# An attention and feed-forward kernel in split float32: keys in chunks of 128, five weight chunks split early, and the splitting work dealt out anew

**Profiler page.** The page is one execution under the profiler, slowest core; times in us unless marked ns, Lnnn a source line. Parts: engine busy times, 40 slices in busy tenths (PEclk is TensorE's granted clock), DMA queues, the critical chain, the costliest instruction groups (busy, mean ns, idle before and its releaser), DMA issues.

```text
span 686.5 us, 9367 instructions
## 1 busy us (share of the span) xinstructions
PE 667.3 (97%) x3223; PEld 588.6 (86%) x3223; DVE 545.6 (79%) x876; ACT 473.7 (69%) x653; POOL 65.5 (10%) x99
## 2 busy tenths in 40 slices
PE   7999899999899999999999999999999999999997
PEld 5665798977889899999889999999999999999996
DVE  4898999999999999989899899999999885443000
ACT  6999699998988558888878657888888532331000
POOL 4423100011011000010111000001111100000000
PEclk9999999999999999999999999999999999999999
DMA  6355377787797759889766558889774527887663
GB/s 152 78 153 156 96 260 260 231 278 251 243 290 252 249 188 246 222 218 298 197 201 220 158 168 228 241 230 264 226 217 166 182 93 234 237 268 249 236 209 61
DMA packets 144575, 144.28 MB, mean 210 GB/s; under 512 B 93560, under 2 KB 118544, under 8 KB 138384
## 3 DMA queue, kind: packets, MB, share of 16 engines
q1 hardware_dynamic: 140368, 140.45, 68.2%
q0 software_dynamic: 2304, 2.89, 1.7%
q10 hardware_dynamic: 1856, 0.34, 0.3%
HBM read 112.90 MB, written 30.76 MB: 209 GB/s over the span
## 4 chain that ended last, share of the span: by engine, by line
PE 59%; issue 23%; DMA 9%; DVE 6%; ACT 2%; POOL 1%; SPq 0%; POOLq 0%; DVEq 0%; ACTq 0%
PE acc_ps L498 14%; PE acc_ps L499 14%; PE acc_ps L500 14%; PE o_ps L452 4%; DMA den_rows<-den_sb 4%; DMA recip_rows<-recip_compact 4%; PE s_ps L437 2%; PE s_ps L431 2%; PE o_ps L473 2%; PE o_ps L477 2%; DMA denom<-recip_rows 1%; POOL denom L1082 1%; DVE prob_lo L814 1%; DVE q_los L787 1%; DMA qk_nat<-in_k 1%
## 5 line engine op out<-in xcount | busy, mean ns | idle before, releaser
L498 PE MATMUL acc_ps<-x_hi,w_pair 128*128 128x448 f32 x379 | 139.4, 368 | 1.8 <-DVE e_sb L919 1.8
L498 PE MATMUL acc_ps<-g_hi,w_pair 128*128 128x448 f32 x384 | 140.7, 366 | 0.0
L499 PE MATMUL acc_ps<-g_lo,w_pair 128*128 128x448 f32 x384 | 140.5, 366 | 0.0
L500 PE MATMUL acc_ps<-g_hi,w_pair 128*128 128x448 f32 x384 | 140.2, 365 | 0.0
L499 PE MATMUL acc_ps<-x_lo,w_pair 128*128 128x448 f32 x379 | 138.7, 366 | 0.0
L500 PE MATMUL acc_ps<-x_hi,w_pair 128*128 128x448 f32 x379 | 138.5, 365 | 0.0
L661 ACT ACTIVATE prob<-s_ps,tanh_scale 112x896 f32<-112x896 f32 x78 | 78.3, 1004 | 22.8 <-PE s_ps L437 22.1
L664 ACT ACTIVATE prob<-prob,cap_sb 112x896 f32<-112x896 f32 x84 | 87.8, 1046 | 2.7
L717 ACT ACTIVATE e_sb<-acc_ps 128x448 f32<-128x448 f32 x64 | 34.6, 540 | 76.1 <-PE acc_ps L500 59.0
L814 DVE TENSOR_TENSOR prob_lo<-prob,prob_hi 112x896 fp32r<-112x896 f32 x72 | 78.0, 1084 | 1.6 <-ACT prob_hi L672 1.6
L498 PEld LDWEIGHTS acc_ps<-x_hi,w_pair 128*128 128x128 f32 x379 | 71.2, 188 | 9.3 <-DVE w_pair L939 2.9
(11 more groups left out here) (90 smaller groups left out, 1001.4 us busy)
## 6 DMA issues: line engine op xcount, KB each, us to landing
w_pair<-w_split SPq DMA_DIRECT2D x48, 768.0 KB, 5.5
w_pair<-w_split SPq DMA_DIRECT2D x36, 1024.0 KB, 5.3
w_split<-w_pair SPq DMA_DIRECT2D x16, 768.0 KB, 5.3
w_split<-w_pair SPq DMA_DIRECT2D x12, 1024.0 KB, 7.4
qk_nat<-in_q SPq DMA_DIRECT2D x72, 112.0 KB, 4.7
qk_nat<-in_k SPq DMA_DIRECT2D x70, 112.0 KB, 4.9
w_raw<-in_moe_w_in SPq DMA_DIRECT2D x16, 384.0 KB, 4.0
w_raw<-in_moe_w_out SPq DMA_DIRECT2D x12, 512.0 KB, 4.8
```

What stands on the lines that cost most here:

```text
L498: nc.tensor.matmul(acc[:, 0:S], wh, rows_hi(a), start=first and a == 0, stop=False)
L499: nc.tensor.matmul(acc[:, 0:S], wh, rows_lo(a), start=False, stop=False)
L500: last = nc.tensor.matmul(acc[:, 0:S], wl, rows_hi(a), start=False, stop=final and a == blocks[-1])
```

**Old kernel.**

| What | Value |
| --- | --- |
| Median of three runs | 690.65 us |
| Profiled execution, its own time | 688.34 us |
| Its span in the profile | 686.5 us |
| TensorE matmul busy | 667.3 us (97%) |
| VectorE busy | 545.6 us (79%) |
| ScalarE busy | 473.7 us (69%) |
| GpSimd busy | 65.5 us (10%) |
| TensorE busy from 80 to 240 us | 151.2 of 160 us |
| DMA engines' mean busy share, 100 to 300 us | 0.80 |
| Granted TensorE clock | 1.00 throughout |

**Reference program.**

```
q, k, v: (4, 12, 448, 64) float32; w_in: (768, 2048); w_out: (2048, 768); cap = 30
scores = q @ k.T / 8
scores = cap * tanh(scores / cap)
attn   = softmax(scores)
x      = (attn @ v), heads side by side          # (1792, 768)
h      = x @ w_in
g      = where(h > 0, h, exp(min(h, 0)) - 1)     # elu
out    = g @ w_out                               # (1792, 768)
```

**Change tried.** The keys are three chunks of 128 and one of 64. The last chunk's score rows 64 to 127 come from zero columns of `k_stack`. In `v_nat` the last 64 values stand twice (in batch 0 the second place is zero), and VectorE writes the low part of the last 64 keys' probabilities into rows 64 to 127 of the high part's tile, so that one product takes both; `prob_lo` has three chunks. Weight chunks 7, 11, 15 and 19 are loaded, split by GpSimd and stored to DRAM in batch 0, and chunk 3 is split by GpSimd at its end; the four are fetched again in the first feed-forward. ScalarE and VectorE make q's high and low parts for 64 partitions only from the second head of batch 1 on, and a transfer issued by GpSimd copies both to the other 64. ScalarE rounds the elu's result, and VectorE subtracts for its low part one task later. The last feed-forward keeps VectorE's rounding.

```diff
+EARLY = (7, 11, 15, 19)
+SPLIT = list(range(LEAD)) + list(EARLY) + [w for w in range(LEAD, KF + 2 * CO) if w not in EARLY]
...
-        k_stack = [sb(f"k_stack{i}", [P, S], F32R) for i in range(2)]
-        q_his = [sb(f"q_his{i}", [P, S], F32R) for i in range(2)]
-        q_los = [sb(f"q_los{i}", [P, S], F32R) for i in range(2)]
-        prob_hi = [sb(f"prob_hi{u}", [T, 2, S], F32R) for u in range(2)]
-        prob_lo = [sb(f"prob_lo{u}", [T, 2, S], F32R) for u in range(2)]
-        v_pair = [sb(f"v_pair{i}", [T, NT, 2, D], F32R) for i in range(2)]
+        k_stack = [sb(f"k_stack{i}", [P, NT * P], F32R) for i in range(2)]
+        q_pair = [sb(f"q_pair{i}", [P, 2, S], F32R) for i in range(2)]
+        prob_hi = [sb(f"prob_hi{u}", [P, 2, S], F32R) for u in range(2)]
+        prob_lo = [sb(f"prob_lo{u}", [P, 2 - u, S], F32R) for u in range(2)]
+        v_pair = [sb(f"v_pair{i}", [P, NT, 2, D], F32R) for i in range(2)]
...
+        q_his = [q_pair[i][:, 0, :] for i in range(2)]
+        q_los = [q_pair[i][:, 1, :] for i in range(2)]
...
+        def v_count(n):
+            return 16 * (2 * (n // 2 + 1) + (max(n - H, -2) // 2 + 1))
...
+        def place(w):
+            return SPLIT.index(w)
+        def stores_before(w):
+            return len([x for x in SPLIT[:place(w)] if x % RING == w % RING])
+        def by_pool(w):
+            return place(w) <= LEAD + len(EARLY)
...
-                sp.dma_start(v_nat[i][:, :, v_cols(i)], v_t[b, s]).then_inc(v_loaded[i], 16)
+                whole, rest = v[b, s, 0:FULL * P, :].rearrange("(c p) d -> p c d", p=P), v[b, s, FULL * P:S, :]
+                sp.dma_start(v_nat[i][:, 0:FULL, v_cols(i)], whole).then_inc(v_loaded[i], 16)
+                sp.dma_start(v_nat[i][0:REST, FULL, v_cols(i)], rest).then_inc(v_loaded[i], 16)
+                if n >= H:
+                    sp.dma_start(v_nat[i][REST:P, FULL, v_cols(i)], rest).then_inc(v_loaded[i], 16)
...
+                if m == 0:
+                    sp.wait_ge(w_stored[w % RING], 16 * (len(EARLY) + 1))
...
-                if m == 0:
-                    if c + LEAD + RAW < CHUNKS:
-                        load_raw(c + LEAD + RAW)
-                    if c + LEAD < CHUNKS:
+                if m == 0 and c + LEAD < CHUNKS:
+                    if c + LEAD in EARLY:
+                        fetch_split(0, c + LEAD)
+                    else:
+                        if place(c + LEAD) + RAW < CHUNKS:
+                            load_raw(SPLIT[place(c + LEAD) + RAW])
                         store_split(c + LEAD)
...
-                    for w in range(RAW, LEAD):
-                        load_raw(w)
-                if 6 <= s < 6 + LEAD:
-                    store_split(s - 6)
-                if s == H - 2:
-                    for w in range(LEAD, LEAD + RAW):
-                        load_raw(w)
+                    load_raw(SPLIT[2])
+                if s in (2, 3, 4, 6, 8, 10):
+                    load_raw(SPLIT[(2, 3, 4, 6, 8, 10).index(s) + 3])
+                if s in (5, 7, 9):
+                    store_split(SPLIT[(s - 5) // 2])
+                if s in (4, 6, 8, 10):
+                    store_split(EARLY[s // 2 - 2])
...
                         pe.wait_ge(q_doubled, n + 1)
+                    elif n == H:
+                        pe.wait_ge(q_hi_ready, n + 1)
                     else:
-                        pe.wait_ge(q_hi_ready, n + 1)
+                        pe.wait_ge(q_copied[i], 16 * ((n - H + 1) // 2))
...
-                    nc.tensor.matmul(s_out[0:T, j, 0:S], k_stack[i][:, c * T:(c + 1) * T], q_his[i][:, :],
+                    nc.tensor.matmul(s_out[:, j, 0:S], k_stack[i][:, c * P:(c + 1) * P], q_his[i][:, :],
...
                 pe.wait_ge(prob_hi_ready, m - FIRST + 1)
-                for j in range(2):
+                for j in range(2 - u):
                     nc.tensor.matmul(o_ps[i][:, 0:S], both[2 * u + j], prob_hi[u][:, j, :],
                                      start=u == 0 and j == 0, stop=False)
                 pe.wait_ge(prob_lo_ready, m - FIRST + 1)
-                for j in range(2):
+                for j in range(2 - u):
                     last = nc.tensor.matmul(o_ps[i][:, 0:S], both[2 * u + j], prob_lo[u][:, j, :],
-                                            start=False, stop=u == 1 and j == 1)
+                                            start=False, stop=False)
+                if u == 1:
+                    last = nc.tensor.matmul(o_ps[i][:, 0:S], both[FULL], prob_hi[1][:, 1, :], start=False, stop=True)
...
+                extra = len(EARLY) if w % RING == LEAD else 0
+                if m == 0 and w in EARLY:
+                    pe.wait_ge(w_fetched[LEAD], 16 * (EARLY.index(w) + 1))
+                elif m == 0:
+                    pe.wait_ge(w_lo_ready, place(w) + 1)
                 else:
-                    pe.wait_ge(w_fetched[w % RING], 16 * ((m - 1) * (CHUNKS // RING) + w // RING + 1))
+                    pe.wait_ge(w_fetched[w % RING], 16 * (extra + (m - 1) * (CHUNKS // RING) + w // RING + 1))
...
-                if n >= H:
+                if n == H:
                     last = nc.scalar.copy(q_his[i][D:P, :], turned[0:D, 0:S])
...
-                if w == LEAD:
-                    act.wait_ge(w_lo_ready, LEAD)
+                i = place(w)
+                act.wait_ge(w_loaded[i % RAW], 16 * (i // RAW + 1))
+                if by_pool(SPLIT[i - 1]):
+                    act.wait_ge(w_lo_ready, i)
                 wait(act, chunk_done, w - RING + 1)
-                wait(act, w_stored[w % RING], 16 * (w // RING))
+                wait(act, w_stored[w % RING], 16 * stores_before(w))
...
+            def round_hidden(b, items):
+                for item in items:
+                    if item[0] == "h":
+                        act.wait_ge(g_sum_ready, (b - 1) * KF + item[1] + 1)
+                        nc.scalar.copy(g_hi[:, item[1], :], e_sb[item[1] % 2][:, :]).then_inc(g_hi_ready, 1)
...
                     if s:
+                        round_hidden(b, plan[s - 1][2])
                         move_half(n - 1)
                     soft_exp(2 * n)
                     gap(b, plan[s][0])
                     round_prob(2 * n)
+                    round_hidden(b, plan[s][0])
                     if s and s % 2 == 0:
                         round_sum(n // 2 - 1)
                     gap(b, plan[s][1])
                     soft_exp(2 * n + 1)
+                    round_hidden(b, plan[s][1])
...
-                for rows in (slice(0, D), slice(D, P)):
+                for rows in (slice(0, D), slice(D, P)) if n <= H else (slice(0, D),):
...
-                nc.vector.tensor_sub(prob_lo[u][:, :, :], prob[u][:, :, :],
-                                     prob_hi[u][:, :, :].bitcast(F32)).then_inc(prob_lo_ready, 1)
+                last = nc.vector.tensor_sub(prob_lo[u][:, :, :], prob[u][:, 0:2 - u, :], prob_hi[u][:, 0:2 - u, :].bitcast(F32))
+                if u == 1:
+                    last = nc.vector.tensor_sub(prob_hi[1][REST:P, 1, :], prob[1][0:REST, 1, :],
+                                                prob_hi[1][0:REST, 1, :].bitcast(F32))
+                last.then_inc(prob_lo_ready, 1)
...
-                dve.wait_ge(g_sum_ready, a + 1)
-                nc.vector.tensor_copy(g_hi[:, t, :], e[:, :]).then_inc(g_hi_ready, 1)
-                dve.wait_ge(g_hi_ready, a + 1)
-                nc.vector.tensor_sub(g_lo[:, t, :], e[:, :], g_hi[:, t, :].bitcast(F32)).then_inc(g_ready, 1)
+                if m == B - 1:
+                    dve.wait_ge(g_sum_ready, a + 1)
+                    nc.vector.tensor_copy(g_hi[:, t, :], e[:, :]).then_inc(g_hi_ready, 1)
+                    low_hidden(B, [("h", t)])
+            def low_hidden(b, items):
+                for item in items:
+                    if item[0] == "h":
+                        t = item[1]
+                        dve.wait_ge(g_hi_ready, (b - 1) * KF + t + 1)
+                        nc.vector.tensor_sub(g_lo[:, t, :], e_sb[t % 2][:, :], g_hi[:, t, :].bitcast(F32)).then_inc(g_ready, 1)
...
+                    if s:
+                        low_hidden(b, plan[s - 1][2])
                     if TURNED <= n + 2 < TOTAL:
                         turn_qk(n + 2)
                     split_v(n)
...
                     sum_chunks(2 * n)
                     gap(b, plan[s][0])
                     low_prob(2 * n)
+                    low_hidden(b, plan[s][0])
                     if j >= COMPACT and s % 2 == 1:
                         invert(b, j, 0)
                         invert(b, j, 1)
...
                     if s and s % 2 == 0:
                         low_sum(n // 2 - 1)
                     sum_chunks(2 * n + 1)
+                    low_hidden(b, plan[s][1])
...
+            def copy_q(n):
+                pool.wait_ge(q_lo_ready, n + 1)
+                pool.dma_start(q_pair[n % 2][D:P, :, :].bitcast(F32),
```

(97 more changed lines are left out.)

9 lines of the change are left out of this document (3 added, 6 removed).

**Effect.** The kernel now needs 5.7% more time.

The changed kernel takes 729.75 us (median of four runs, 726.48 to 738.91), where the kernel before takes 690.01 us beside it. The ratio is 1.0566, with a 95% interval of 1.0515 to 1.0616: 5.7% slower, on the other side of the forecast of 679.4 us, and above its range. The longest run, 738.91 us, counts as a slow one and is left out of the ratio, which is why the ratio is a little under that of the medians. The profiled execution took 730.1 us, with a span of 728.2 us and a mean granted TensorE clock of 0.973 (before: 1.00).

What follows compares the result with a forecast made beforehand. TensorE was taken to set the pace from about 240 us, with waits on busy VectorE in the first feed-forward batch. 690.65 - 7.3 - 4.5 - 0.5 (later batches) + 1 = 679.4 us, range 674.5 to 685.5.

Steps and rivals of the forecast that it cites:

- the copy has most of a 12 us head to land in: In each head, the transfer copying q was expected to have most of 12 us to land; no cost was charged.
- its strongest rival: GpSimd hands over q or the fifth pair late, 0.4 us for each of 33; about 695 us; slower given 0.04.
- 4 instead of 1 us at the start: Feed-forward start: the forecast allowed 1 us for GpSimd delaying the first hidden tiles; its slower case some 4 us.
- the 4.5 us that stay: First feed-forward batch: TensorE holes the forecast expected to win back, 4.5 of 8.8 us; in the slower case they stay.
- 36 removed products give 7.3 us: TensorE's stream from about 240 us: one matmul fewer for each of 36 heads, 0.204 us each, saves 7.3 us.
- 4.5 us back in the first feed-forward batch, since VectorE loses 18 us of work: 80 to 240 us: VectorE loses some 18 us of 150, returning 4.5 of TensorE's 8.8 us waits; ScalarE about level.
- 1 us had been allowed: Feed-forward start: five more GpSimd splits ahead of the fifth pair's normalising may hold up first hidden tiles, 1 us.

**Why the prediction was wrong.**

**The main cause** of the 40 us is the copy of q to the other 64 partitions by a transfer that GpSimd issues. With that part alone undone the kernel took 696.1 us (1.0095 of the kernel before) in place of 729.75 us (1.0566), and that part alone, added to the kernel before, cost 3.4%. The copy is late for two reasons that add up. It stands in GpSimd's list behind waits for the denominators' transfers, which put its issue up to 6.5 us behind q's low part, and it then takes a further 5.3 us in the median, up to 10.2 us, to land. In the ten heads where TensorE stopped for it, the two together took 7.7 to 16.3 us, where TensorE wanted q 4.6 to 11.5 us after its low part was ready. Either delay alone costs little, the sum much: with the waits moved behind the copy 1.0197 was measured, and with the waits kept but a 1 us instruction of GpSimd in place of the transfer 1.0105, as good as no copy at all. Most missed deadlines were paid twice. TensorE stood idle for 35.2 us in these ten heads, and after seven of the ten stops it ran at 1.2 GHz for a while (0.37 us for a product instead of 0.20); the lower clock took some 19.5 us more over the run.

**The step "the copy has most of a 12 us head to land in" is the one that failed.** A head's length is not the slack. What counts is the time from q's low part to the scores that read it: in the head with the longest stop from 165.4 to 172.7 us, 7.3 us, and that had to hold GpSimd's own waits too. The trace before had GpSimd's share of it: its waits for the denominators' transfers, 48.0 and 43.3 us for twelve each, so 3.6 to 4 us a time. The prediction named this mechanism as its strongest rival and priced it at 0.4 us for each of 33 heads, 13.2 us; it came as stops of 1.5 to 6.7 us in ten heads, 35.2 us. The price was far too low, because it averaged over heads instead of adding the delays in the heads that have them, and because it left the clock out. The rival's sum doesn't come out either: 13.2 us, 4 instead of 1 us at the start and the 4.5 us that stay, on top of 679.4, make about 700 us and not 695.

**"36 removed products give 7.3 us"** took the share of busy time for the limit. The arithmetic on TensorE was right (36 fewer matmuls of 0.204 us), but with only this part made the kernel became 0.5% slower, 693.35 us. What the traces show in its place is more waiting for VectorE: 15.5 us of TensorE's waits end with a result of VectorE, 9.4 before. At 400.6 us the kernel before has VectorE's low part of the probabilities ready just when TensorE's product reads it. With the chunks changed VectorE has 6.9 us more to do over the run, mostly because the last low part is made by two instructions of 0.61 and 0.62 us in place of one of 1.08; here it is 3.7 us later than before, and TensorE stops for 2.98 us. In the profiled execution the 7.3 us came back as 6.2 us more idle time and 6.1 us at the lower clock; over all runs the granted clock differs by only 0.002 in the median, so waits take the larger part there. That VectorE's longer list is what makes it late is argued from this, not shown: two variants that had 18 to 23 us less on VectorE than before, one without waits for q (1.0095) and one with 5.3 us of them (1.0105), were no faster.

**"4.5 us back in the first feed-forward batch, since VectorE loses 18 us of work"** did not show. VectorE's busy time between 80 and 240 us fell from 153.3 to 130.9 us, in part because less of the program ran there (711 matmuls, 753 before): TensorE's own busy time fell from 151.2 to 145.0 us, since it was waiting for q. Without the copy of q VectorE keeps 7 of those 18 us to do, as q's other low parts, and that kernel was at 1.0095. With the elu's rounding put back on VectorE in it as well the ratio was 1.0035, with overlapping intervals. ScalarE is busy for 9.71 of 10 us in a part of that batch (110 to 120 us) before the change, so it had little room for that rounding; the move cost 0 to 1% and brought nothing.

**What held:** the early splits on GpSimd hardly move the start of the feed-forward. The first elu begins at 80.5 us instead of 79.7, where 1 us had been allowed, and with the chunks of 128 alone beside them the kernels with and without the early splits measure 1.0035 and 1.0053.

**Left open:** what the elu's rounding alone costs, within its 0.6%; and why the chunks of 128 don't bring their 7.3 us. A lighter list of VectorE was not enough in the two variants that had it, but in one ScalarE had 19 us more to do than before, and in the other GpSimd's copy slowed VectorE's instructions; a lighter VectorE with neither was not tried. No run separates these.

**What to carry to other kernels.**

When work is moved to a transfer, take the slack from the trace as "result ready" to "result wanted", and add to the landing time every wait that stands before the issue in the issuing engine's list. Where one engine is busy for 97% of the run and another for 95% of a stretch of it, a count of removed work on the first is no gain yet: 7.3 us taken from TensorE and 6.9 us added to VectorE made this kernel 0.5% slower. And on TensorE a stop is to be priced at its own length plus what the lower clock may take afterwards: here 29.5 us more of idleness came with another 19.5 us, behind seven stops of ten.

**What the runs showed of the hardware.**

A transfer of 224 KB from SBUF to SBUF landed after 5.3 us in the median, between 2.6 and 10.2 us, beside a mean busy share of the DMA engines of 0.75 to 0.79 in these batches. The twelve copies that were issued right behind the two spreading transfers of the reciprocals (112 KB each) took 7.5 us in the median, the other 23 took 5.0; no run shows whether it is these transfers ahead of them that make the difference. The Trainium skill, "DMA: Bandwidth & Descriptors", section "Anatomy of one DMA — SWDGE (gpsimd) path", gives a fixed cost of about 2.0 us plus the bytes at 436 GB/s. By the Trainium skill's two figures an estimate is 2.5 us for this size. The fastest landing of 2.6 us agrees; the median is twice that. The traffic of the weights may be the reason; no run here shows it alone.

GpSimd's copy of q, 1.01 us each in the mean, was the better way here, but it is not free for VectorE, whose busy time was 522.8 us with it and 503.8 us in the reordered variant with the transfer, for the same 829 instructions. One group of VectorE, with GpSimd's copy and then with the transfer:

```profile
L859 DVE CAST v_pair<-v_nat 128x256 fp32r<-128x256 f32 x36 | 15.0, 416 | 0.0
```

```profile
L859 DVE CAST v_pair<-v_nat 128x256 fp32r<-128x256 f32 x36 | 9.8, 273 | 0.0
```

This cast follows q's low part, so GpSimd's copy often runs beside it. The 17 casts that overlap a copy took 0.58 us in the mean, the other 19 of the same kernel 0.27. The Trainium skill, "SBUF — State Buffer", section "Terms", describes a port pair that VectorE and GpSimd share, exclusive for a whole instruction; the longer casts agree with it.
